# Gated linear attention and two feed-forward layers in one kernel: tiles of 512 tokens across the batches, experts as the outer loop, attention in 64-token chunks on small array tiles

### What does this kernel compute?

```python
# q, k, v, f_logit: (4, 8, 768, 48)   x: (3072, 384)   all float32
def _attn_ref(q, k, v, f_logit):
    f = 1.0 / (1.0 + np.exp(-f_logit))
    for t in range(S):
        state = f[:, :, t, :, None] * state + np.einsum('bhd,bhe->bhde', k[:, :, t], v[:, :, t])
        y[:, :, t] = np.einsum('bhd,bhde->bhe', q[:, :, t], state)

def _moe_ref(x, domain_probs, w1, w2):       # w1 (4, 384, 1024), w2 (4, 1024, 384)
    p = domain_probs / (domain_probs.sum(-1, keepdims=True) + 1e-09)
    for e in range(E):
        h = np.maximum(x @ w1[e], 0.0)
        out += p[:, e:e + 1] * (h @ w2[e])

def _moe2_ref(x, w1, w2, w3, w_out):         # w1, w2 (384, 1024), w3 (1024, 1024), w_out (1024, 384)
    a = x @ w1
    b = x @ w2
    h = a * b @ w3
    return h @ w_out

# attention, then (tokens, heads * 48) through _moe_ref, then through _moe2_ref
```

### What does the change do?

Tokens of all batches form one row of 3072, cut into 6 tiles of 512. The outer loop goes over the 4 experts and the second layer, the inner one over the 6 tiles, so each weight half is loaded and split once. x (high and low) and the running sums x2 of each tile go out to DRAM and come back for each expert; the product w3 @ w_out is stored to DRAM as well and split into high and low parts during the last expert. Attention works on 4 heads (a "quad") of a 512-token tile, in chunks of 64 tokens: six levels (1 to 32) instead of seven, each with 32 matmuls of 48x64 weights on four array tiles in the order `TILES`; the state update and both parts of y now also use 48 or 64 rows by 48 columns of the array, and y comes out feature-major and is moved into place by DMA instead of PE transposes. Q is scaled by DVE, K by POOL; the diagonal is put into the score matrix by a predicated copy. All of the attention after the first tile is laid between the matmuls of the first expert, one step of attention after every two "pieces" (three matmuls each) of the layers. The matmuls of the layers become 128x512 each, 288 groups of nine in the first products and 240 in the second, against 384 and 320 groups of nine 128x384 before. The inputs are laid out by the host in tiles.

```diff
-LEVELS = [1, 2, 4, 8, 16, 32, 64]
+LEVELS = [1, 2, 4, 8, 16, 32]
 HALF = P // 2
 
...
-    NR, NH, NF = 3, 3, 2
-    KEYS = 64
-    PARTS = P // KEYS
+    NR, NH, NF, NS = 3, 3, 2, 3
-    PER_GROUP = NTB * FT
-    T_ALL = B * G * PER_GROUP
+    NL = len(LEVELS)
+    PER_GROUP = NT * FT
+    S_ALL = U_ALL * FT
+    S_SECOND = E * PER_GROUP
+    QUADS = NT * NQ
+    W34_PARTS = 4
+    Y_PIECES = 5
+    ATT_RATE = 0.5
+    TILES = ((0, 0), (1, 1), (0, 1), (1, 0))
...
+        def quad_parts(n, steps):
             steps.append(("prepare", n))
             yield
+            for li in range(NL):
                 steps.append(("level", n, li))
                 yield
             steps.append(("turn_k", n))
             yield
             steps.append(("update", n))
+            steps.append(("diag_set", n))
             yield
+            steps.append(("y_state", n))
+            steps.append(("y_scores", n))
+            if n + NS < QUADS:
+                steps.append(("quad_load", n + NS))
+            steps.append(("y_out", n))
             yield
...
+        def second_part(steps, att):
+            credit = 0
+
+            def piece(what, *index):
+                nonlocal credit
+                steps.append((what, *index))
+                credit += ATT_RATE
+                if credit >= 1:
+                    credit -= 1
+                    run(att)
+
+            for s in range(S_ALL + LAG):
+                u, ft = divmod(s, FT)
+                g, t = divmod(u, NT)
+                within = s < S_ALL
                 if within:
+                    if g == E and ft == 0 and t == 0:
+                        steps.append(("attention_over",))
+                    for which in range(1 if g < E else 2):
+                        for k in range(KT):
+                            piece("first", s, which, k)
+                    steps.append(("h_high", s))
+                if s >= LAG:
+                    for m in range(KT):
+                        piece("second", s - LAG, m)
+                        if m == 0 and within:
+                            steps.append(("h_low", s))
+                    if (s - LAG) % FT == FT - 1:
+                        steps.append(("tile_sums", (s - LAG) // FT))
...
+            def scale_k(n, size):
+                K, f = halves(k_of(n), size), halves(f_of(n), size)
+                hb = size // 2
+                w.wait_ge(f_sigmoid[n % 2], quad_value(n))
+                w.wait_ge(level_done[n % 2], level_value(n, log2(hb)))
+                if size > 2:
+                    w.wait_ge(f_product[n % 2], product_value(n, hb))
+                right = f[:, :, 1, hb - 1:hb]
+                eng.tensor_tensor(K[:, :, 0, :], K[:, :, 0, :], right.to_broadcast([ROWS, NP * TN // size, hb]),
+                                  ALU.mult).then_inc(k_scaled[n % 2], 1)
+
+            def product(n, size):
+                f, hb = halves(f_of(n), size), size // 2
+                w.wait_ge(k_scaled[n % 2], product_value(n, size))
+                w.wait_ge(q_scaled[n % 2], scaled_value(n, 1))
+                eng.tensor_tensor(f[:, :, 1, hb - 1], f[:, :, 0, hb - 1], f[:, :, 1, hb - 1],
+                                  ALU.mult).then_inc(f_product[n % 2], 1)
+
...
-            def scale(n, size):
-                QK = slots[slot_of(n)][0]
-                hb, m = size // 2, S // size
-                view = QK[0:ROWS, 0:2, :].rearrange("p t (m two i) -> p t m two i", two=2, i=hb)
-                left, right = products_of(n, size)
+            for bank in banks:
+                eng.memset(bank[:, :], 0.0).then_inc(banks_zeroed, 1)
+
+            def scale_q(n, size):
+                Q, f = halves(q_of(n), size), halves(f_of(n), size)
+                hb = size // 2
                 w.wait_ge(level_done[n % 2], level_value(n, log2(hb)))
                 if size > 2:
                     w.wait_ge(f_product[n % 2], product_value(n, hb))
-                eng.tensor_tensor(view[:, 0, :, 1, :], view[:, 0, :, 1, :],
-                                  left.to_broadcast([ROWS, m, hb]), ALU.mult)
-                eng.tensor_tensor(view[:, 1, :, 0, :], view[:, 1, :, 0, :],
-                                  right.to_broadcast([ROWS, m, hb]), ALU.mult).then_inc(qk_scaled[n % 2], 1)
+                left = f[:, :, 0, hb - 1:hb]
+                eng.tensor_tensor(Q[:, :, 1, :], Q[:, :, 1, :], left.to_broadcast([ROWS, NP * TN // size, hb]),
+                                  ALU.mult).then_inc(q_scaled[n % 2], 1)
 
...
             def state(n):
-                f, state, bank = slots[slot_of(n)][1], states[n % 2], banks[bank_of["update", n, 0]]
-                w.wait_ge(update_done[n % 2], pair_value(n))
-                w.wait_ge(own_head_loaded, 16)
-                w.wait_ge(f_product[n % 2], product_value(n, P))
+                t, f = n // NQ, f_of(n)
+                two = [banks[bank_of["update", n, b]] for b in range(2)]
+                w.wait_ge(update_done[n % 2], quad_value(n))
+                w.wait_ge(f_product[n % 2], product_value(n, HALF))
                 if n >= 2:
-                    w.wait_ge(y_done[n % 2], pair_value(n - 2, 1, 2))
-                eng.tensor_tensor(
-                    state[0:ROWS, :, :], bank[0:ROWS, 0:(CH - 1) * 2 * D].rearrange("p (c e) -> p c e", e=2 * D),
-                    own_head[0:ROWS, :].unsqueeze(1).to_broadcast([ROWS, CH - 1, 2 * D]), ALU.mult).then_inc(state_done[n % 2], 1)
-                for c in range(1, CH - 1):
-                    w.wait_ge(state_done[n % 2], pair_value(n, c - 1, CH - 1))
-                    eng.scalar_tensor_tensor(
-                        state[0:ROWS, c, :], state[0:ROWS, c - 1, :], f[0:ROWS, (c + 1) * P - 1:(c + 1) * P],
-                        state[0:ROWS, c, :], ALU.mult, ALU.add).then_inc(state_done[n % 2], 1)
-
+                    w.wait_ge(y_state_done[n % 2], quad_value(n - 2))
+                    w.wait_ge(state_done[n % 2], state_value(n - 2, NG - 1, NP - 1))
+                for gi in range(NG):
+                    c, b = divmod(gi, 2)
+                    for pair in range(NP):
+                        at = (pair * NC + c) * D
+                        added = two[b][0:ROWS, at:at + D]
+                        to = state_into(n, gi + 1)[0:ROWS, pair, :]
+                        if gi:
+                            w.wait_ge(state_done[n % 2], state_value(n, gi - 1, pair))
+                        if starts_batch(t, gi):
+                            eng.tensor_copy(to, added).then_inc(state_done[n % 2], 1)
+                        else:
+                            last = HALF * (gi + 1) - 1
+                            eng.scalar_tensor_tensor(to, state_into(n, gi)[0:ROWS, pair, :], f[0:ROWS, pair, last:last + 1], added,
+                                                     ALU.mult, ALU.add).then_inc(state_done[n % 2], 1)
+
+            scale_first = True
             for what, *index in STEPS:
-                if what == "prepare":
+                if what == "banks_handed_over":
...
+                elif what == "diag_set":
+                    n, = index
+                    t, qd = divmod(n, NQ)
+                    w.wait_ge(diag_sum, NC * (t + 1))
+                    w.wait_ge(eye_loaded, 16)
+                    w.wait_ge(scores_zeroed[qd], 1)
+                    if n >= 2:
+                        w.wait_ge(y_done[qd], quad_value(n - 2))
+                    blocks = NP * NC * 2
+                    eng.copy_predicated(
+                        scores[qd][:, :, :, :].rearrange("p g a n -> p (g a) n"), eye[:, :].unsqueeze(1).to_broadcast([P, blocks, HALF]),
+                        diag[t % 2][:, qd, :, :, :].rearrange("p t c a -> p (t c a)").unsqueeze(2).to_broadcast([P, blocks, HALF]),
+                    ).then_inc(diag_set[qd], 1)
...
 
-                size, slot = LEVELS[li], slot_of(n)
-                K, right = slots[slot][0][:, 1, :], right_queries(n, size)
-                w.wait_ge(qk_scaled[n % 2], scaled_value(n, size))
-                w.wait_ge(k_loaded[slot], loaded_value(n))
-                two = [take("level", n, li, t) for t in range(2)]
-                for c in range(CH):
-                    for part in range(PARTS if size < HALF else 1):
-                        keys = slice(part * KEYS, part * KEYS + min(KEYS, P if size < HALF else HALF))
-                        for t, bank in enumerate(two):
-                            rows = slice(64 * t, 64 * t + D)
-                            out = bank[keys, c * HALF:(c + 1) * HALF].rearrange("p (m i) -> p m i", i=size)
-                            made = eng.matmul(out, K[rows, c * P + keys.start:c * P + keys.stop], right[rows, c], start=True, stop=True)
+                size = LEVELS[li]
+                K, right = k_of(n), halves(q_of(n), 2 * size)[:, :, 1, :]
+                m = HALF // (2 * size)
+                w.wait_ge(q_scaled[n % 2], scaled_value(n, size))
+                if li:
```

(185 more changed lines are left out.)

968 lines of the change are left out of this document (456 added, 512 removed).

### Where does the old version spend its time?

One profiled execution on the slowest core, in us unless ns is written; L12 is line 12 of the kernel. 1 busy time (PEld: TensorE's weight loads), 2 busy tenths in 40 slices (PEclk: granted clock), 3 DMA queues, 4 the chain that ended last, 5 costly groups with the idle time before them and its releaser, 6 DMA issues.

```text
span 1427.8 us, 28293 instructions
## 1 busy us (share of the span) xinstructions
PE 1363.8 (96%) x12376; PEld 1323.4 (93%) x12376; DVE 660.3 (46%) x1185; ACT 365.4 (26%) x662; POOL 460.1 (32%) x404
## 2 busy tenths in 40 slices
PE   3888999999999999999999989999999999999998
PEld 3877899989999899999999989999999999999998
DVE  7896665562233656654223466556223222222232
ACT  1122121312232222222232312131223323222321
POOL 2212342435221423342440324252522124334410
PEclk9999999999999999999999999999999999999999
DMA  7524423212120623130211343121311123123100
GB/s 196 145 57 129 142 70 81 76 52 79 44 67 20 207 60 111 37 103 24 78 67 39 108 134 102 50 60 42 100 35 54 39 94 100 39 62 100 45 1 34
DMA packets 68379, 110.10 MB, mean 77 GB/s; under 512 B 5152, under 2 KB 43168, under 8 KB 68256
## 3 DMA queue, kind: packets, MB, share of 16 engines
q1 hardware_dynamic: 68256, 108.30, 25.5%
HBM read 103.51 MB, written 4.77 MB: 76 GB/s over the span
## 4 chain that ended last, share of the span: by engine, by line
PE 80%; DMA 6%; DVE 6%; POOL 3%; SPq 2%; issue 2%; ACT 1%; POOLq 0%; DVEq 0%
PE hps L852 14%; PE hps L854 13%; PE hps L853 13%; PE acc L852 11%; PE acc L854 11%; PE acc L853 11%; DMA kn_sb<-k_nat 6%; PE ring L869 4%; PE ring L905 2%; DVE scores L708 1%; PE ring L902 1%; POOL w_half_lo L575 1%; POOL qn_sb L551 1%; PE ring L888 1%; DVE qk_sb L688 1%
## 5 line engine op out<-in xcount | busy, mean ns | idle before, releaser
L575 POOL TENSOR_TENSOR w_half_lo<-raw,w_half_hi 128x768 fp32r<-128x768 f32 x156 | 287.9, 1849 | 382.9 <-ACT w_half_hi L641 382.9
L852 PE MATMUL hps<-x_hi,w_half_hi 128*128 128x384 f32 x1152 | 401.7, 349 | 7.5 <-POOL w_half_lo L575 3.2
L854 PE MATMUL hps<-x_hi,w_half_lo 128*128 128x384 f32 x1152 | 387.5, 336 | 0.0
L853 PE MATMUL hps<-x_lo,w_half_hi 128*128 128x384 f32 x1152 | 387.4, 336 | 0.0
L650 ACT ACTIVATE h_hi<-hps 128x384 fp32r<-128x384 f32 x256 | 126.0, 492 | 722.0 <-PE hps L854 722.0
L854 PE MATMUL acc<-h_hi,w_half_lo 128*128 128x384 f32 x768 | 257.6, 335 | 0.0
L852 PE MATMUL acc<-h_hi,w_half_hi 128*128 128x384 f32 x768 | 257.6, 335 | 0.0
L853 PE MATMUL acc<-h_lo,w_half_hi 128*128 128x384 f32 x768 | 257.3, 335 | 0.0
L810 DVE SCALAR_TENSOR_TENSOR h_lo<-hps,h_hi 128x384 fp32r<-128x384 f32 x256 | 141.6, 555 | 242.4 <-ACT h_hi L650 242.4
L852 PEld LDWEIGHTS hps<-x_hi,w_half_hi 128*128 128x128 f32 x1152 | 217.4, 189 | 16.6 <-issue 5.5
L853 PEld LDWEIGHTS hps<-x_lo,w_half_hi 128*128 128x128 f32 x1152 | 218.0, 189 | 0.0
(11 more groups left out here) (101 smaller groups left out, 1241.8 us busy)
## 6 DMA issues: line engine op xcount, KB each, us to landing
raw<-w SPq DMA_DIRECT2D x64, 768.0 KB, 4.6
raw<-m2w SPq DMA_DIRECT2D x16, 768.0 KB, 4.5
p_bc<-probs_dram SPq DMA_DIRECT2D x16, 384.0 KB, 3.8
vy_sb<-v_nat SPq DMA_DIRECT2D x4, 1152.0 KB, 10.0
qn_sb<-q_nat SPq DMA_DIRECT2D x24, 192.0 KB, 2.5
kn_sb<-k_nat SPq DMA_DIRECT2D x24, 192.0 KB, 2.7
outT<-x_acc SPq DMA_DIRECT2D x8, 576.0 KB, 3.0
f_sb<-fT SPq DMA_DIRECT2D x30, 144.0 KB, 2.9
```

Of the source, the lines that this page charges most:

```text
L575: eng.tensor_tensor(lo[:, cols], raw[:, cols], hi[:, cols].bitcast(F32), ALU.subtract).then_inc(w_split, 1)
L852: eng.matmul(bank, l_hi, r_hi, start=start, stop=False)
L853: eng.matmul(bank, l_hi, r_lo, start=False, stop=False)
L854: return eng.matmul(bank, l_lo, r_hi, start=False, stop=stop)
```

### What were the times without the change?

| | before |
|---|---|
| median of 3 runs | 1427.02 us (1425.75 to 1429.14) |
| the profiled execution | 1429.58 us, span of its trace 1427.8 us |
| PE matmul busy | 1363.8 us (96%), 12376 instructions |
| PE weight load busy | 1323.4 us (93%) |
| DVE busy | 660.3 us (46%) |
| POOL busy | 460.1 us (32%) |
| ACT busy | 365.4 us (26%) |
| DMA | 110.10 MB, mean 77 GB/s |
| PE busy in 0 to 50, 50 to 100, 100 to 150, 150 to 180 us | 23.25, 44.57, 41.97, 26.89 us |
| DVE busy in the same stretches | 38.70, 44.14, 33.66, 19.87 us |
| PE busy in 300 to 400 us | 99.81 us of 100 |

### What was predicted before the run?

The prediction took PE, busy 96% of the span, as the bound. It summed 1,077 us large matmuls, 33 us w3 @ w_out, 150 us small matmuls and 60 us idle to 1,320 us, between 1,255 and 1,390.

### Did it help?

Change in run time: -3.9%.

| | before | after |
|---|---|---|
| median | 1427.11 us (1425.75 to 1429.14, 4 runs) | 1373.16 us (1367.89 to 1375.28, 4 runs) |
| ratio of the times | | 0.9611, 95% interval 0.9595 to 0.9627 |
| span of the trace | 1427.8 us | 1369.3 us |
| PE busy / idle in the span | 1363.8 / 64.0 us | 1277.5 / 91.8 us |
| DVE, ACT, POOL busy | 660.3, 365.4, 460.1 us | 497.7, 284.1, 363.7 us |

What follows compares the result with a forecast made beforehand.

Steps and rivals of the forecast that it cites:

- Large matmuls: Layer matmuls on PE: 4,752 of 512 columns at 226.7 ns, 13.4 ns of it fixed, cost 1,077 us, saving 22 us.
- Small matmuls: Attention matmuls on PE: scores at 17 ns, state and y at 25 ns, plus 96 transposes: 150 us, 82 less.
- Idle time: PE waiting: 35 us at the start and 25 us of waits in the first expert, 60 us in all.
- The strongest way to a slower kernel: On PE: proportional large matmuls 1,132 us, small ones paid per instruction 195 us, idle 110 us: 1,437 us; slower given 0.05.

### Why the forecast held, and where its sum missed

The change was forecast to take 1,320 us (1,255 to 1,390), faster; it took 1373.16 us against 1427.11 us. The direction and the range hold, the sum was 53 us short: 32 us of idle time, 17 us of work on PE, and 4 us by which the median lies over the span of the profiled execution.

**The main cause of the gain is less work on PE: 86 us less busy time (1363.8 to 1277.5 us).** Two parts of it were tried, in one execution each, where four of the changed kernel lie within 7.4 us. With the state update and both parts of y put back on the full array the kernel took 1412.7 us, 39.6 us more. With each 512-column matmul issued as two of 256 it took 1432.9 us, 59.8 us more or 12.6 ns for each added matmul, so that the 1,584 large matmuls saved by tiles of 512 (6,336 to 4,752) are worth 20 to 22 us. The rest is some 25 us by difference, and no run took it alone. It lies in the transposes of y that are gone (72 matmuls, a group of 11.9 us) and in the levels, whose groups hold 126 us before and 96 us after; groups overlap their neighbours at the ends, so these do not add up to PE's busy time. The halved width of the levels' matmuls is worth little: with 64 columns again the kernel took 1376.1 us, 2.9 us more and inside the noise. What their smaller number (4,608 instead of 4,992) and their longer runs (64 instead of 24 or 48) are worth was not tried.

**Part of it was given back: PE idles 91.8 us instead of 64.0,** 10 us more before the first layer matmul (37.2 to 47.1 us) and 17 us more behind it (27.0 to 44.3 us).

Point by point:

- *Large matmuls: 13.4 ns fixed for each, so 226.7 ns at 512 columns, 22 us saved.* It held: 226.7 ns in the trace, and 120 ns at 256 columns when each was split in two.
- *Small matmuls: 150 us, with scores at 17 ns because they have half the columns.* The size of a score matmul held (64 instructions in 1.13 to 1.14 us, 17.7 ns), its reason failed: with 64 columns again the 64 took 1.16 us and the kernel 1376.1 us, where 6.5 ns more for each would have made 1,400 us. The 23 ns of the kernel before were a group's busy time over its count, and by that reading the score matmuls after cost 20 ns. The Trainium skill's page "TensorEngine Tiling (Array Packing)", section "Instruction Overhead", says that a matmul over one column takes as long as one over 60; that twice the columns cost only 5.4 us in the levels' group agrees with it roughly. What is left of PE's busy time without the large matmuls at full rate is 1277.5 - 1077 - 33 = 167 us, 17 us over the term. 6,848 small ones at 17.7 ns and 96 transposes at 117 ns are 132 us; by estimate, the other 35 us are large matmuls that started late behind small ones and stretches at the lower clock.
- *Idle time: 60 us.* This is the step that failed, by 32 us. For the start I took 35 us and it was 47.1 us; for the rest 25 us and it was 44.7 us, of which 41.2 us lie in the first expert. The 35 us came down from 43 us in the first 180 us of the kernel before, but 6 of these lay behind its first layer matmul. Six waits of 3.3 to 9.6 us make 38 of the 47 us; the last, 5.0 us, ends as POOL ends the second piece of the split of the first expert's weights (115.64 us, PE's weight load at 115.71 us). In the first expert I had weighed DVE's busy time against PE's (51 of 55 us per tile). In the trace DVE was busy only 65% of that stretch, 35 of 54 us per tile, and its selects themselves waited 77 us over the run for the score matmuls; PE still waited 41 us. So the busy share did not tell the waits.
- *The strongest way to a slower kernel* asked for a cost proportional to columns, small matmuls paid per instruction, and 110 us idle. The first did not come: 1,584 fewer large matmuls saved 20 to 22 us. The second came without the loss that I had priced (17.7 ns each, where 195 us is some 26 ns each), and idle time came to 92 us.

What makes the 41 us in the first expert is settled only in part. Without the waits for the diagonal's loads the kernel took 1372.8 us, so these were not it. With DVE's and POOL's level work cut to an eighth idle time fell to 26.7 us and the time to 1362.0 us (1354.5 to 1372.8), so what goes with the elements of these instructions is a third of it. Another 10 us are gaps in which PE waited for nothing that the profile names ("issue"), and these stayed at 10 to 12 us in the thinned kernels. Two of the eight between 140 and 440 us, one inside the 64 matmuls of a level, one before the last of three large matmuls:

```profile
152.16 1.01 PE L977 MATMUL ring<-qkf 48*64 48x32 f32 x55
155.21 0.32 PE L977 MATMUL ring<-qkf 48*64 48x32 f32 x9 [2.04 <-issue]
233.79 0.39 PE L958 MATMUL hps<-x_hi,w_half_lo 128*128 128x512 f32 x1 [1.97 <-issue]
```

Each of the eight ended 1.2 to 1.7 us after a 16 KB packet of the instruction queue (q8 in the profile) had landed, of which one came every 6.5 us in this stretch. The kernel before has no such gap, and with the state update and y on the full array, 1,472 fewer matmuls, one of 1.1 us was left there. That PE had run through its instructions in the runs of small matmuls fits all of this; no run changed the loading, so it is not shown. The rest are waits for the selects that free the banks (10.6 us in four waits, 6.1 us with both thinned) and for the chained state steps (5.7 and 4.5 us). That steps of attention now follow one another after six large matmuls (1.36 us) instead of a whole step of the layers (18 matmuls, 3.1 us) could explain them; this was not tried.

PE also ran at a lower clock than before the change. The timeline of PE where the first part ends:

```profile
115.74 0.76 PE L956 MATMUL hps<-x_hi,w_half_hi 128*128 128x512 f32 x1 [4.99 <-issue]
116.31 0.63 PE L957 MATMUL hps<-x_lo,w_half_hi 128*128 128x512 f32 x1
116.73 0.63 PE L958 MATMUL hps<-x_hi,w_half_lo 128*128 128x512 f32 x1
```

After 5 us without work the matmuls start 0.42 us apart, 512 columns at 1.2 GHz. The granted clock over the whole span was 0.976 to 0.989 in the four runs of the changed kernel, against 0.989 to 0.994 in fourteen of the kernel before that ran beside the experiments. Among the four, 0.989 went with a span of 1369.3 us and 0.976 with 1373.5 us; with the level work of both engines thinned, 0.987 went with 1352.7 us and 0.974 with 1371.0 us. In the traces, the thinned kernels have 13 and 21 us less idle time than the changed one in the first 440 us and end 3 and 11 us earlier. Part of the difference went into the clock, 0.94 and 0.93 instead of 0.97 there, but as it varies as much between runs of one kernel, it is not shown that the thinning lowered it.

### What carries over to other kernels?

Where PE is the bound, count instructions before columns: a large matmul with its weight load cost 13.3 ns over its columns at the three widths seen (256, 384, 512), and one of 64 columns or fewer on a 64-row tile of the array 15 to 20 ns in a run of 56 to 64, with 1.14 us for 64 of 32 columns and 1.16 us for 64 of 64. The scores of a quad with V took 1.11 us as 64 matmuls with 64x48 weights and 3.74 us as 32 with 128x128 weights. When work is packed closer on the bounding engine, price the waits anew from the distance between dependent steps, not from the busy share of the helper engines, and look at the granted clock behind idle gaps. Giving the two halves of a job to DVE and POOL gains little where they take turns at it.

### What did the hardware show that was not expected?

A 112x64 multiplication on DVE with both inputs in SBUF took 919 ns while POOL multiplied 112x512, and 261 ns when POOL's had an eighth of the columns. The Trainium skill, "SBUF — State Buffer", section "SBUF: two separate sides", calls the port pair that DVE and GpSimd share an exclusive lock that holds for a whole instruction, taken also by a DVE operation with two inputs in SBUF against a GpSimd one that reads SBUF. These two numbers agree with it.

The state update and both parts of y cost PE 93 us by their groups with weights of 112 to 128 columns, and 50 us on tiles of 48 and 64, although the small form has almost three times as many instructions (2,240 against 768).

PE's gaps without a named wait beside the attention, eight in 300 us and 10.4 us in all, ended 1.2 to 1.7 us after a 16 KB packet of the instruction queue each time.
